# Attention's two heads of a pair on alternating partitions, with another order of work on TensorE and ScalarE

## The edit

The heads of a pair alternate over the partitions, also in the exponentials. The clears cover all 128 partitions, and so the first loads wait for them rather than the first matmuls. TensorE does the products with V ahead of the transposes of the outputs; ScalarE does the exponentials ahead of the outputs' copies.

```diff
-            Pr = sb("Pr", [P, 2, HP, 2, KEYS], F32, first)
+            Pr = sb("Pr", [P, 2, HP, KEYS, 2], F32, first)
 def kq_half(r, f):
-            return KQ[r % KS][64 * f:64 * f + 64, at:at + KN + QN]
+            return KQ[r % KS][f:P:2, at:at + KN + QN]
-        def kq_none(i, f):
-            return KQ[i][64 * f:64 * f + 64, (1 - f) * (KN + QN):(1 - f) * (KN + QN) + KN]
+        def kq_zeros(i, f):
+            return KQ[i][:, f * (KN + QN):f * (KN + QN) + KN]
 def v_half(r, f):
-            return Vw[64 * f:64 * f + 64, r % VS, f].rearrange("p c h d -> p (c h d)")
-        def v_none(i, f):
-            return Vw[64 * f:64 * f + 64, i, 1 - f].rearrange("p c h d -> p (c h d)")
+            return Vw[f:P:2, r % VS, f].rearrange("p c h d -> p (c h d)")
+        def v_zeros(i, f):
+            return Vw[:, i, f].rearrange("p c h d -> p (c h d)")
 SyncE, load_kq(r):
                 if r >= KS:
                     sp.wait_ge(a_s, r - KS + 1)
+                else:
+                    sp.wait_ge(s_clear, r + 1 + min(r, VS))
+                    sp.wait_ge(d_clear, r + 1 + min(r, VS))
 SyncE, load_v(r):
+                else:
+                    sp.wait_ge(s_clear, 2 * r + 2)
+                    sp.wait_ge(d_clear, 2 * r + 2)
 GpSimd, start:
-            nc.gpsimd.memset(ident[:, :], 0.0).then_inc(s_zero, 1)
+            for i in range(KS):
+                nc.gpsimd.memset(kq_zeros(i, 1), 0.0).then_inc(s_clear, 1)
+                if i < VS:
+                    nc.gpsimd.memset(v_zeros(i, 1), 0.0).then_inc(s_clear, 1)
+                if i == 0:
+                    nc.gpsimd.memset(ident[:, :], 0.0).then_inc(s_zero, 1)
 TensorE, scores(r) and weigh_v(r):
-                    pe.wait_ge(s_clear, ...)
-                    pe.wait_ge(d_clear, ...)
 TensorE, rounds:
+                if r > 0:
+                    weigh_v(r - 1)
                 if r > 1:
                     transpose_o(r - 2)
-                if r > 0:
-                    weigh_v(r - 1)
 ScalarE, exps(r):
-                nc.scalar.activation(Pr[:, r % 2], Df[:, :, :, :], ACT.Exp, scale=SCALE).then_inc(a_exp, 1)
+                nc.scalar.activation(Pr[:, r % 2].rearrange("p h n f -> p h f n"), Df[:, :, :, :], ACT.Exp,
+                                     scale=SCALE).then_inc(a_exp, 1)
 ScalarE, rounds:
                 if r > 0:
                     copy_pt(r - 1)
-                if r > 1:
-                    x_quad(r - 2)
 ...
                 if r + 1 < R:
                     exps(r + 1)
+                if r > 1:
+                    x_quad(r - 2)
 VectorE, denominators(r):
-                nc.vector.tensor_reduce(esum[:, :, :, 0], Pr[:, r % 2], AX.X, ALU.add).then_inc(a_sum, 1)
+                nc.vector.tensor_reduce(esum[:, :, :, 0], Pr[:, r % 2].rearrange("p h n f -> p h f n"), AX.X,
+                                        ALU.add).then_inc(a_sum, 1)
```

More of the change, by code:

```diff
@@ L623, in _ @@
                                     base=0, pattern=[[-1, P]], channel_multiplier=1).then_inc(s_zero, 1)
[L624 to L632, removed]
             nc.gpsimd.memset(wg[:, :, :], 0.0).then_inc(s_wgz, 1)
@@ L702, in clear @@
                 pool.wait_ge(a_exp, r + 1)
-                p = Pr[:, r % 2].rearrange("p h f n -> p (h f) n")
+                p = Pr[:, r % 2].rearrange("p h n f -> p h (n f)")
                 if r % G == 0:
-                    none, base, sign = p[:, :, 0:LEFT], -CHUNK, 1
+                    none, base, sign = p[:, :, 0:2 * LEFT], -CHUNK, 1
                 else:
-                    none, base, sign = p[:, :, KEYS - RIGHT:KEYS], QUAD - CHUNK - 1, -1
+                    none, base, sign = p[:, :, 2 * (KEYS - RIGHT):2 * KEYS], QUAD - CHUNK - 1, -1
                 nc.gpsimd.affine_select(out=none, in_=none, compare_op=ALU.is_ge, fill=0.0, base=base,
-                                        pattern=[[0, HEADS], [0, none.shape[2]]],
+                                        pattern=[[0, HP], [0, none.shape[2]]],
                                         channel_multiplier=sign).then_inc(a_pad, 1)
@@ L851, in scores @@
                 pe.wait_ge(s_kq[r % KS], 32 * (r // KS + 1))
-                if r < KS:
-                    pe.wait_ge(s_clear, r + 1 + min(r, VS))
-                    pe.wait_ge(d_clear, r + 1 + min(r, VS))
                 if r > 1:
@@ L876, in weigh_v @@
                 pe.wait_ge(s_v[r % VS], 32 * (r // VS + 1))
-                if r < VS:
-                    pe.wait_ge(s_clear, 2 * r + 2)
-                    pe.wait_ge(d_clear, 2 * r + 2)
                 if r > 1:
@@ L1542, in _ @@
             for i in range(KS):
-                nc.vector.memset(kq_none(i, 0), 0.0).then_inc(d_clear, 1)
+                nc.vector.memset(kq_zeros(i, 0), 0.0).then_inc(d_clear, 1)
                 if i < VS:
-                    nc.vector.memset(v_none(i, 0), 0.0).then_inc(d_clear, 1)
+                    nc.vector.memset(v_zeros(i, 0), 0.0).then_inc(d_clear, 1)
             nc.vector.memset(esum[:, :, :, 1], EPS).then_inc(a_den, 1)
```

## The computation

```python
# attention: 4 batches, 8 heads, 768 rows, 64 dims, 8 memory keys
for c in range(nc):                       # chunks of 32 rows
    k_full = concat([mem_k, k[l_start:r_end]])   # 16 rows left, 32 own, 8 right: 64 keys
    scores = scale * matmul(q_c, k_full.T)
    a = exp(scores - max(scores))
    out[:, :, c_start:c_end] = matmul(a / (sum(a) + 1e-9), v_full)
# then two layers over the 3072 rows
x = matmul((x @ w_a) * (x @ w_b), w_out)          # 512 -> 1536 -> 512
# gates P by 8 rounds of normalizing rows and columns, then 8 experts
for e in range(8):
    out += P[:, e:e+1] * (maximum(x @ w1[e], 0) @ w2[e])
```

## The kernel as it stood

| what | value |
|---|---|
| time, median of 3 runs | 2572.74 us (2571.33 to 2576.02) |
| the profiled execution's own time | 2577.67 us |
| its span | 2574.1 us |
| PE busy, of the span | 98% |
| PE busy in 20 to 40, 60 to 80, 180 to 200 us | 15.00, 12.65, 20.00 of 20 us |
| first and last matmul on a KQ tile start at | 7.8 and 118.1 us |
| VectorE in a round of attention, mean ns | 687 + 692 + 691 + 676 + 170 + 203 |
| ScalarE in a round of attention, mean ns | 626 + 594 + 597 |
| chain of waits, 0 to 165 us | DMA KQ 39.0% |
| 32 warm-up matmul records on `ident` | 6.3 us, before the first scores |
| clears of a KQ half and a Vw half on GpSimd | 707 and 946 ns |

### Profiler output for the unedited kernel

How to read it: one execution, slowest core, us unless ns; L and a number is a source line. 1 busy time by engine, 2 the same in 40 slices (tenths; PEclk the granted TensorE clock), 3 DMA queues, 4 the chain that set the end, 5 groups by cost and what they waited for, 6 DMA issues and landing times.

```text
span 2574.1 us, 33728 instructions
## 1 busy us (share of the span) xinstructions
PE 2524.8 (98%) x12514; PEld 2073.1 (81%) x12514; DVE 1518.8 (59%) x2229; ACT 950.0 (37%) x1574; POOL 1592.3 (62%) x1315
## 2 busy tenths in 40 slices
PE   7799999999999999999999999999999999999999
PEld 5578888888788888888888888888887888888887
DVE  6644544644676555555575666665666666666656
ACT  3443322322434433343333333333344333333333
POOL 2455400200777777777767777777679677777776
PEclk9999999999999999999999999999999999999999
DMA  9955533334366666666666545545555565455453
GB/s 231 271 210 222 211 148 147 148 147 171 136 233 238 257 250 252 246 233 234 249 256 222 218 181 206 212 182 213 194 195 206 196 222 216 184 205 213 181 221 134
DMA packets 122154, 533.53 MB, mean 207 GB/s; under 512 B 9928, under 2 KB 49032, under 8 KB 102792
## 3 DMA queue, kind: packets, MB, share of 16 engines
q1 hardware_dynamic: 121992, 531.39, 56.3%
HBM read 370.82 MB, written 160.53 MB: 206 GB/s over the span
## 4 chain that ended last, share of the span: by engine, by line
PE 91%; DMA 4%; POOL 2%; DVE 1%; SPq 1%; issue 1%; ACT 1%; ACTq 0%; DVEq 0%
PE banks L918 47%; PE banks L1017 22%; PE banks L995 20%; DMA KQ<-in_kq_dram 2%; DMA W<-w_kept 1%; POOL X L697 1%; SPq L422 0%; PE banks L884 0%; PE banks L859 0%; POOL H L815 0%; SPq L429 0%; DVE Y L1652 0%; DVE tmp L1575 0%; ACT X L1188 0%; PE banks L1038 0%
## 5 line engine op out<-in xcount | busy, mean ns | idle before, releaser
L918 PE MATMUL banks<-X,W 128*128 128x512 f32 x5550 | 1395.9, 390 | 7.2 <-POOL X L697 2.4
L918 PEld LDWEIGHTS banks<-X,W 128*128 128x128 f32 x5550 | 1039.1, 188 | 232.7 <-issue 8.2
L815 POOL TENSOR_TENSOR H<-tmp,H 128x512 fp32r<-128x512 f32 x448 | 577.9, 1302 | 309.3 <-ACT H L1400 309.2
L1017 PE MATMUL banks<-H,W2n 128*128 128x512 f32 x2688 | 681.9, 389 | 2.3 <-POOL H L815 2.2
L1652 DVE TENSOR_TENSOR Y<-Y,banks 128x512 f32<-128x512 f32 x752 | 496.8, 683 | 292.5 <-PE banks L1017 292.5
L1017 PEld LDWEIGHTS banks<-H,W2n 128*128 128x128 f32 x2688 | 504.3, 188 | 108.6 <-POOL H L815 3.4
L1400 ACT ACTIVATE H<-tmp 128x512 fp32r<-128x512 f32 x448 | 275.2, 628 | 466.3 <-DVE tmp L1682 242.0
L995 PE MATMUL banks<-W,hid 128*128 128x512 f32 x1536 | 385.1, 389 | 1.1 <-POOL W L669 1.1
L995 PEld LDWEIGHTS banks<-W,hid 128*128 128x128 f32 x1536 | 288.2, 188 | 61.5 <-POOL W L669 1.6
L697 POOL TENSOR_TENSOR X<-Y,X 128x1024 fp32r<-128x1024 f32 x30 | 76.6, 2559 | 375.1 <-ACT X L1188 375.0
L1629 DVE SCALAR_TENSOR_TENSOR Y<-banks,gate,Y 128x512 f32<-128x512 f32 x224 | 167.2, 747 | 166.1 <-PE banks L995 165.0
(11 more groups left out here) (106 smaller groups left out, 1923.6 us busy)
## 6 DMA issues: line engine op xcount, KB each, us to landing
W<-w_kept SPq DMA_DIRECT2D x88, 1792.0 KB, 11.3
W2n<-w2n_kept SPq DMA_DIRECT2D x64, 1536.0 KB, 8.3
w_kept<-W SPq DMA_DIRECT2D x44, 1792.0 KB, 8.0
raw<-in_moe_w_dram SPq DMA_DIRECT2D x64, 512.0 KB, 4.3
w2n_kept<-W SPq DMA_DIRECT2D x32, 1024.0 KB, 7.9
w2n_kept<-tmp SPq DMA_DIRECT2D x64, 512.0 KB, 8.1
W2n<-w2n_kept SPq DMA_DIRECT2D x64, 256.0 KB, 3.0
KQ<-in_kq_dram SPq DMA_DIRECT2D x48, 312.0 KB, 12.3
```

What stands on the lines that cost most here:

```text
L815: nc.gpsimd.tensor_tensor(H[:, pos, 1], hidden_at(k, pos), H[:, pos, 0].bitcast(F32), ALU.subtract).then_inc(h_lo, 1)
L918: last = nc.tensor.matmul(into[:, :], W1[:, c % 2, ws, w_slot, kc, :], X[:, pos, xs, kc, :], start=(start and kc == 0 and n == 0), stop=(k ...
L1017: last = nc.tensor.matmul(b_half[pair][half][:, :], W2n[k % 2][:, a, blk, half * P:(half + 1) * P], H[:, h, b, :], start=(q in (0, 5) and ...
```

## On the chip

The edit saved 0.87% of the run time.

| | before | after |
|---|---|---|
| time, median (runs) | 2574.36 us (4) | 2551.48 us (4) |
| ratio, 95% interval | | 0.9913 (0.9896 to 0.9930) |
| span of the profiled execution | 2574.1 us | 2549.5 us |
| first and last scores matmul starts at | 7.8 and 118.1 us | 12.9 and 93.6 us |
| one round (last less first, over 23) | 4.80 us | 3.51 us |

The kernel became 22.9 us faster by the medians, 24.6 us by the two spans. The last scores start 24.5 us earlier, so the whole of it is in attention and all that follows keeps it. It is made of two parts of opposite sign: 23 rounds at 1.29 us less each are 29.6 us, and the first scores start 5.1 us later.

A forecast was written before the change was run, and what follows sets the result against it. The prediction took loads of KQ and Vw, each onto half of the partitions, to bound the first 120 us. 24 x (4.8 - 4.0) = 19 us gained, less 1.5 us of later start, gave 2555 us, range 2545 to 2567 us.

The forecast's parts named there:

- That the loads bound the stage: First 120 us: loads of KQ and Vw, not TensorE, set the pace; 1.16 MB a round at 248 GB/s, 4.7 us.
- That the half was the reason: Attention's loads: writing one contiguous half of the partitions makes them slow; alternating partitions would give about 400 GB/s.
- The named way to no gain: Attention's loads: 64 rows or transfer size cause the slow rate, 248 GB/s stays, 2574 us; chance within 0.2%: 0.09.
- The round after, put at 3.9 to 4.1 us: Attention round after the change: TensorE's 3.27 us plus hand-overs with VectorE, down from 4.8 us; 19 us gained over 24 rounds.
- The floor of 3.27 us: Attention round: TensorE's four steps, 0.59 + 1.01 + 0.59 + 1.08 us, bound it once loads take 2.9 us.
- The hand-overs: Attention round: passing work between TensorE and VectorE (3.12 us) lifts the round from 3.27 to 3.9 to 4.1 us.
- the two reorderings "mostly keep that figure low": TensorE's and ScalarE's new orders in attention: they mostly hold the round at 3.9 to 4.1 us; no separate gain given.
- That the strided exponentials cost nothing: ScalarE in attention: no visible cost from exponentials written with a stride, since ScalarE needs only 1.8 us a round.
- The later start, put at 1.5 us: Kernel start: identity cleared behind two larger clears (0.7 + 0.9 us), so warm-up and first scores begin about 1.5 us later.
- The sum: Whole kernel: 19 us gained in attention's rounds, less about 1.5 us of later start, leaves 17.5 us, or 2555 us.
- the dense work behind attention would keep the gain: After attention: TensorE's dense work follows and keeps the gain, 17.5 us.

## Review

### Why the prediction was right, and where its terms were off

**The cause.** Attention was bound by loads that each wrote one half of the partitions, 0 to 63 or 64 to 127. Loads alone, without compute, ran at 206 GB/s onto partitions 0 to 63 and at 412 GB/s onto every second of 128, with rows of the same number and size. Alternating the heads therefore sped up every load (those of keys and queries land in 5.1 instead of 12.3 us), and a round of attention fell from 4.80 to 3.51 us over 24 rounds. With the new layout alone, without the new orders of work, the kernel took 2549.02 us (ratio to before 0.9907), the full change 2551.48 us (0.9913).

**That the loads bound the stage.** The prediction took it from DMA engines that were busy all of the time at 248 GB/s, and from 1.16 MB a round at that rate, 4.7 us, which is the pace that was seen. Right: with the later loads left out of the kernel before, nothing else changed, it took 2545.87 us (ratio 0.9909). The waits in its trace alone would have shown half of that: of TensorE's 23.7 idle us from 20 to 100 us, 12.3 are put down to loads of keys and queries and 11.4 to nothing, and without the later loads 0.2 us of the second kind are left.

**That the half was the reason.** The prediction argued it from other loads of the kernel, onto 128 partitions, that ran at 400 to 460 GB/s (in some slices of 1 us only 336 to 373). Right, but the argument was looser than the outcome: those loads also had more rows and longer ones. Loads alone, onto one set of partitions after another, took these apart. 32 to 95, contiguous and 64 long, gave 410 GB/s, and every second partition of 0 to 63 only 209; what counts is not "half of the partitions" and not stride, but which ones. The Trainium skill's page "SBUF — State Buffer", section "Door 1: The DMA port swizzle", names the rule, 16 ports picked by bits of the partition number; the twelve sets of partitions that were loaded here agree with it. The named way to no gain, 64 rows or small rows as the cause, is excluded by the same run.

**The round after, put at 3.9 to 4.1 us.** Too slow: 3.51 us was measured. The floor of 3.27 us, summed from TensorE's four steps, was good: rounds without a break take 3.20 us with the new layout alone, and in the kernel before with the later loads left out. The hand-overs that were added to it, 0.6 to 0.8 us a round, rested on no row. In the kernel after the whole round is 0.24 us over the floor on average. This term was worth 24 x 0.8 = 19 us in the sum and measured 23 x 1.29 = 29.6 us.

**That the two reorderings "mostly keep that figure low".** Wrong. With the loads of before they changed nothing (ratio 1.0006, 0.9993 to 1.0019). With the new layout TensorE's new order cost: with it alone the kernel took 2559.26 us, with both orders 2552.08 us, with ScalarE's alone 2550.01 us, in one comparison. With the later loads left out, the kernel after took 2551.49 us and with the orders of before 2546.52 us. The products with V now follow the scores at once and wait for ScalarE's copy, 9.5 us in all; the order of before filled that time with the transposes of the outputs. The wait stays when the later loads are left out (10.3 us), so it belongs to the order.

**That the strided exponentials cost nothing.** Right for the round, not for the instructions. These got slower, from 626 to 730 ns, and their sums on VectorE from 676 to 718 ns. But with the later loads left out and the orders of before, eight or nine rounds in a row took 3.20 us each in either layout, at TensorE's own pace.

**The later start, put at 1.5 us.** It was 5.1 us (first scores at 12.9 instead of 7.8 us). The prediction saw two clears ahead of the identity's first instruction and missed that its second one stood behind all eight; TensorE's warm-up waits for that one, and began at 7.32 us. With the identity built first the scores started at 6.7 us, the last ones 4.9 us before those of the kernel after, and the kernel took 2547.18 us (0.9902).

**The sum.** 19 - 1.5 = 17.5 us was forecast, 22.9 us measured by the medians (24.5 us by the last scores, 29.6 - 5.1): both terms were too small, by 10 and 3.6 us, and they cancelled in part. That the total came within 5.4 us is to that extent luck. That the dense work behind attention would keep the gain was right: the last scores start 24.5 us earlier and the span is 24.6 us shorter.

**Beyond the change.** The layout with the identity first and the orders of before took 2545.88 us, ratio 0.9898 (0.9882 to 0.9913), 6.2 us under the kernel after.

### What to carry to other kernels

When the DMA engines are busy all of the time, look at the GB/s beside it and compare it with other loads of the same kernel: a full share at half of the rate points to where the bytes go, not to how many there are. Once the bound is lifted, every order of work that hid behind it counts anew; so test layout and order apart, and look at what a step waits for before its neighbour is moved away. Follow the start-up chain in full, to the last instruction that its first wait needs; and look at what waits next, for an earlier start is not kept one for one: of 6.2 us here 4.9 reached the last scores, and of 5.1 us with the other order of work 1.8.

### What the runs showed of the hardware that was not expected

- Half of the partitions is not slow as such, which the prediction took it to be: 64 contiguous partitions from 32 to 95 load as fast as 128 (410 and 411 GB/s), and 32 partitions, every fourth, too (413); 0 to 63 and 0 to 31 give 206 and 205, 0 to 15 gives 109.
- Two queued transfers to 0 to 63 and to 64 to 127 don't complement each other: 210 GB/s in turn, 206 for one half alone.
- A mixture of alternating and half loads in one queue ran at 255 GB/s, not at the 284 of its parts. Not explained.
- ScalarE's 128x512 exponential, written with a step of two values, took 730 to 745 ns instead of 626; VectorE's sum over it, read with that step, 718 to 728 instead of 676.
- TensorE stopped inside groups of 32 matmuls between which the kernel has no wait: for 2.85 us at 45.3 us in the kernel before, and for 0.49 to 1.54 us in kernels with the new layout. With the later loads left out no such stop is in 20 to 100 us. What they are is open.
